# Attention and an MLP in one launch: a new order for caps, one gate and the raw rows of queries and keys

## The diff under test

SyncE's list: the raw rows of the third pair are loaded before the first step, the later raw rows for the first head of a pair stand before the load of the values, and a move waits for the move before it. ScalarE's list: the tanh of block 0's third chunk stands before the high part of block 1's x. VectorE's list: block 0's third gate and the cap of its fourth chunk stand before `lower_sums(4)`; the last block is written out, with the cap of chunk 2 between the gate of chunk 1 and its sums.

```diff
--- before.py
+++ after.py
@@ -435,6 +435,8 @@
             def move_qk(e, p, m):
                 if (e, p) == (1, 1):
                     return
+                if p > 1 + e:
+                    sp.wait_ge(qk_moved[e], 32 * (p - 1 - e))
                 sp.wait_ge(rope_done[e], p)
                 sp.dma_start(qk_b[D:P, e, m, :], qk_a[0:D, e, m, :]).then_inc(qk_moved[e], 16)
                 sp.dma_start(qk_b[0:D, e, m, 0:SIDE], qk_a[D:P, e, m, 0:SIDE]).then_inc(qk_moved[e], 16)
@@ -459,17 +461,17 @@
             def first_half(n, m):
                 if real(n + 1):
                     move_qk(0, n + 1, 1 - m)
+                if n > 0 and real(n + 2):
+                    load_raw(0, n + 2)
                 if real(n):
                     load_v(0, n)
-                if real(n + 2):
-                    load_raw(0, n + 2)
                 if real(n - 1):
                     store_x(0, n - 1)
                 if real(n + 1):
                     move_qk(1, n + 1, 1 - m)
 
             def second_half(n, m):
-                if real(n + 2):
+                if n > 0 and real(n + 2):
                     load_raw(1, n + 2)
                 if real(n):
                     load_w(n, m)
@@ -489,6 +491,8 @@
             load_second(0)
             sp.dma_start(id_f[:], ident).then_inc(id_loaded, 16)
             load_second(1)
+            for e in range(2):
+                load_raw(e, 2)
             for n in range(13):
                 step(n, n % 2)
 
@@ -1113,8 +1117,8 @@
             copy_second_h()
             take_reciprocals(1, 1)
             tanh_softplus(0, 1)
+            tanh_softplus(0, 2)
             x_high_part(1)
-            tanh_softplus(0, 2)
             weights_high(5)
             tanh_softplus(0, 3)
             weights_high(6)
@@ -1293,10 +1297,13 @@
                 nc.vector.tensor_tensor(s[:, :, 2, :], g[:, :, 1, 0, :], s[:, :, 1, :],
                                         ALU.subtract).then_inc(s_made, 1)
 
+            def sums(b, c):
+                sums_of_gates(b, c, slice(0, 2), sums_until(b, c))
+
             def prepare(b, c):
                 gate(b, c)
-                if c < 3:
-                    sums_of_gates(b, c, slice(0, 2), sums_until(b, c))
+                if c < CHUNKS - 1:
+                    sums(b, c)
 
             def split_part(b, c, part):
 
@@ -1378,9 +1385,10 @@
             split(0, 0)
             prepare(0, 1)
             split(0, 1)
+            gate(0, 2)
+            cap(0, 3)
             lower_sums(4)
-            cap(0, 3)
-            prepare(0, 2)
+            sums(0, 2)
             split_part(0, 2, 0)
             weights_low(5)
             split_part(0, 2, 1)
@@ -1410,7 +1418,22 @@
             with dve.Fori(1, NB - 2) as b:
                 one_block(b, True)
             one_block(NB - 2, True)
-            one_block(NB - 1, False)
+
+            end = NB - 1
+            cap(end, 1)
+            sum_y_early(end - 1)
+            split_part(end, 0, 0)
+            sum_y(end - 1)
+            split_part(end, 0, 1)
+            gate(end, 1)
+            cap(end, 2)
+            sums(end, 1)
+            split(end, 1)
+            prepare(end, 2)
+            cap(end, 3)
+            split(end, 2)
+            prepare(end, 3)
+            split(end, 3)
             sum_y_early(NB - 1)
             sum_y(NB - 1)
 
```

## The program it belongs to

```python
q_rot, k_rot = (rotate(q), rotate(k))
scores = scale * np.matmul(q_rot, k_rot.transpose(0, 1, 3, 2))
attn = np.exp(scores - np.max(scores, axis=-1, keepdims=True))
attn = attn / (np.sum(attn, axis=-1, keepdims=True) + 1e-09)
x = ...                     # (attn @ v), tokens by heads and dimensions: (2304, 512)
h = x @ w_in
sp = np.where(h > 20.0, h, np.log1p(np.exp(np.minimum(h, 20.0))))
g = h * np.tanh(sp)
return (g @ w_out).astype(np.float32)
```

## Baseline

| | |
|---|---|
| Median of three runs | 613.63 us |
| The profiled execution: its own time, its span | 615.73 us, 613.5 us |
| TensorE (PE) busy | 604.7 us, 99% |
| VectorE (DVE) busy | 466.3 us, 76% |
| ScalarE (ACT) busy | 402.1 us, 66% |
| GpSimd (POOL) busy | 246.9 us, 40% |
| Granted TensorE clock, mean | 0.997 |
| Chain that ended last: PE, DVE, DMA, ACT | 91%, 3%, 2%, 2% |

### Its profile

How to read it: one execution, slowest core, us unless ns; L and a number is a source line. 1 busy time by engine, 2 the same in 40 slices (tenths; PEclk the granted TensorE clock), 3 DMA queues, 4 the chain that set the end, 5 groups by cost and what they waited for, 6 DMA issues and landing times.

```text
span 613.5 us, 15343 instructions
## 1 busy us (share of the span) xinstructions
PE 604.7 (99%) x6066; PEld 530.9 (87%) x6066; DVE 466.3 (76%) x804; ACT 402.1 (66%) x632; POOL 246.9 (40%) x242
## 2 busy tenths in 40 slices
PE   8999999999999999999999999999999999999996
PEld 5666666666666689999999999999999999999996
DVE  6878878778878788988668678678686587686774
ACT  5978878878878887956564645637556646447360
POOL 2878888898989555301302204004013022040000
PEclk9999999999999999999999999999999999999998
DMA  5677867777666740102102101121021021010000
GB/s 197 180 229 227 257 184 210 226 224 233 203 190 184 209 111 2 35 1 69 35 2 70 34 34 34 34 67 36 0 68 34 0 68 34 26 42 0 34 0 35
DMA packets 44960, 59.19 MB, mean 96 GB/s; under 512 B 4976, under 2 KB 32688, under 8 KB 44912
## 3 DMA queue, kind: packets, MB, share of 16 engines
q1 hardware_dynamic: 44912, 58.54, 32.2%
HBM read 42.60 MB, written 9.51 MB: 85 GB/s over the span
## 4 chain that ended last, share of the span: by engine, by line
PE 91%; DVE 3%; DMA 2%; ACT 2%; issue 1%; POOL 1%; ACTq 0%; SPq 0%; DVEq 0%; POOLq 0%
PE ps_s L797 13%; PE ps_s L723 12%; PE ps_h L877 10%; PE ps_h L879 10%; PE ps_h L878 10%; PE ps_y L891 9%; PE ps_y L890 9%; PE ps_y L892 9%; PE ps_t L765 7%; PE ps_t L783 1%; DMA start_t<-start_in 1%; DMA wout_raw<-qk_in 1%; DVE m_sb L1279 1%; DVE m_sb L1267 1%; POOL wout_raw L596 0%
## 5 line engine op out<-in xcount | busy, mean ns | idle before, releaser
L877 PE MATMUL ps_h<-xb_h,win_hi 128*128 128x256 f32 x576 | 159.9, 278 | 0.5 <-DVE y_sb L1279 0.5
L879 PE MATMUL ps_h<-xb_h,win_lo 128*128 128x256 f32 x576 | 159.6, 277 | 0.0
L878 PE MATMUL ps_h<-xb_l,win_hi 128*128 128x256 f32 x576 | 159.5, 277 | 0.0
L647 POOL TENSOR_TENSOR x_raw<-x_raw,y_sb 128x256 f32<-128x256 f32 x36 | 34.8, 995 | 228.1 <-DMA y_sb<-r_early 130.8
L1074 ACT ACTIVATE m_sb<-m_sb 128x1024 f32<-128x1024 f32 x35 | 37.1, 1061 | 136.3 <-DVE m_sb L1267 136.1
L1177 DVE TENSOR_SCALAR_CACHE_REDUCE minus_s<-ps_s 128x576 f32<-128x576 f32 x144 | 106.0, 753 | 26.5 <-PE ps_s L723 24.2
L877 PEld LDWEIGHTS ps_h<-xb_h,win_hi 128*128 128x128 f32 x576 | 108.3, 188 | 1.2 <-DVE y_sb L1279 0.7
L879 PEld LDWEIGHTS ps_h<-xb_h,win_lo 128*128 128x128 f32 x576 | 108.2, 188 | 0.0
L878 PEld LDWEIGHTS ps_h<-xb_l,win_hi 128*128 128x128 f32 x576 | 108.1, 188 | 0.0
L890 PE MATMUL ps_y<-wout_hi,gh 128*128 128x256 f32 x360 | 102.0, 283 | 2.1 <-DVE gl L1322 2.1
L891 PE MATMUL ps_y<-wout_lo,gh 128*128 128x256 f32 x360 | 102.1, 284 | 0.0
(11 more groups left out here) (107 smaller groups left out, 1272.2 us busy)
## 6 DMA issues: line engine op xcount, KB each, us to landing
raw_b<-qk_in SPq DMA_DIRECT2D x15, 576.0 KB, 4.8
start_t<-qk_in SPq DMA_DIRECT2D x14, 576.0 KB, 5.0
v_st<-v_in SPq DMA_DIRECT2D x32, 160.0 KB, 3.8
x_transposed<-xt SPq DMA_DIRECT2D x64, 72.0 KB, 3.9
x_raw<-x_transposed SPq DMA_DIRECT2D x9, 512.0 KB, 3.9
y_out<-y_sb SPq DMA_DIRECT2D x18, 256.0 KB, 2.1
qk_b<-qk_a SPq DMA_DIRECT2D x29, 144.0 KB, 2.6
win_raw<-w_in SPq DMA_DIRECT2D x16, 256.0 KB, 4.9
```

Of the source, the lines that this page charges most:

```text
L877: nc.tensor.matmul(o, wh, xb_h[:, k, :], start=(k == 0), stop=False)
L878: nc.tensor.matmul(o, wh, xb_l[:, k, :], start=False, stop=False)
L879: mm = nc.tensor.matmul(o, wl, xb_h[:, k, :], start=False, stop=(k == KC - 1))
```

## Forecast, written ahead of the run

The prediction took TensorE, busy 99% of the span, as the bound, so only its waits could shrink: 1.6 (last block) + 0.4 (block 0) + 0.1 (start) = 2.1 us, 613.6 to 611.5 us; range 610.3 to 613.0 in 8 of 10.

## Timing with the edit

Run time went down by 0.64%.

| | before | after |
|---|---|---|
| Median (range), six executions each | 615.25 us (613.61 to 616.16) | 611.08 us (610.44 to 611.58) |
| Ratio after/before, 95% interval | | 0.9936 (0.9918 to 0.9954) |
| Profiled execution: time, span | 615.73 us, 613.5 us | 611.58 us, 609.4 us |
| Mean granted clock of that execution | 0.997 | 1.000 |

The change made the kernel 0.64% faster: 3.9 us by the means, 4.2 us by the medians. The two profiled executions differ by 4.1 us of span, and the two traces say where these went.

The account below looks back on a forecast made before the run.

Parts of the forecast that it names:

- likeliest outcome: Whole kernel: a time within 0.5% of before, chance 0.78, against 0.17 for faster by over 0.5% and 0.05 for slower.
- The cap moved ahead of the sums wins 1.6 us: Last block: chunk 2's cap before chunk 1's sums of gates shrinks TensorE's wait from 2.1 to about 0.5 us.
- Block 0 wins 0.4 us through `t_lo`, not through the earlier gate: Block 0: VectorE's list has no idle time; `t_lo` leaving the overlap with GpSimd (1.49 against 0.95 us) wins some 0.4.
- The raw rows win 0.1 us, as TensorE doesn't wait for the third pair: Start: earlier raw rows feed the third pair, for which TensorE doesn't wait; the second pair's 1.1 us wait stays; 0.1 counted.
- The starting point: Whole kernel before the change: 613.6 us, from which the predicted gain of 2.1 us was taken to reach 611.5.
- The way to more: Start: the 1.1 us wait for the second pair's move goes too, giving 610.4 us; no chance of its own given.

## Afterwards

### Why the prediction's range held and its likeliest outcome did not

The forecast was 611.5 us, 610.3 to 613.0, from a gain of 2.1 us, with 0.78 for a change within 0.5% and 0.17 for faster by more. Measured were 611.08 us, 0.64% faster. Against the 613.63 us that it started from this would be 0.4%; against the kernel before as the six executions have it, it is more.

The main cause: in the kernel before, TensorE waited 2.1 us for the last gate before the last projection. The change takes 1.7 us of this wait, and with it a fall of TensorE's granted clock to half, which stretched the last 48 matmuls by 1.5 us in the profiled execution. With the last block's list alone changed, the last gate came 1.7 us sooner within its block and no execution of ten had the fall; with this list put back into the changed kernel, the 2.1 us were back and the fall was in 5 of 10; with the wait of the old kernel filled by 16 matmuls of no use, the fall was in none of ten. Over all kernels that keep the wait it came in 44 of 82 timed executions (and in the two more that are known by their trace alone), over those without it in none of 26. The wait and its clock are 2.1 to 2.9 of the 4 us; the rest came from block 0 and the start.

Point by point:

- **The cap moved ahead of the sums wins 1.6 us.** Right: the wait shrank from 2.1 to 0.4 us, the last gate came 1.69 us sooner within its block, and with this part alone the mean span fell by 1.5 us. Removing it from the full change costs 1.9 (both without the fall; the two kernels were not timed beside each other).
- **What the wait does to the clock.** This is the term that was missing. The prediction took the projection behind the wait as given, so it put the clock at nothing. The page of before had the hint: the last of its 40 slices shows the clock at 8 where all others have 9, and the mean is 0.997. The fall costs 1.3 to 2.0 us when it comes (mean spans of one kernel with and without it), and it comes about every second time, so it adds 0.6 to 1.0 us to the mean of the kernel before.
- **Block 0 wins 0.4 us through `t_lo`, not through the earlier gate.** The mechanism is right: TensorE's wait for the gate turned into one for `t_lo`, since VectorE's list has no idle time. The size was 0.67, in this pair of traces as in all three traces with the new order against three with the old: 0.55 from `t_lo` at 0.94 us instead of 1.49, and 0.12 because the gate is no longer followed at once by the sums that read it (the next operation starts 1.13 us after it, before 1.25). Why `t_lo` took 1.49 is argued only: it began in the middle of the second of GpSimd's four operations on xb_l, 0.6 us before the third. One that began 1.1 us later in the same work, 0.2 us before GpSimd's next operation, took 1.05, and after the change it began at 253.96, behind the last of them, which ended at 253.77. The Trainium skill, "SBUF — State Buffer", section "Who interferes with whom", says that a VectorE operation with two inputs in SBUF and a GpSimd operation that reads SBUF contend for one port pair, and that whichever comes second waits for the whole of the other. By that rule the cost hangs on where in GpSimd's operation `t_lo` falls, and the gate, with one input in PSUM, is free of it. The trace agrees: 1.49, 1.05 and 0.94 us, with 0.6, 0.2 and nothing left to wait, and 1.21 us for the gate at each place. No run moved `t_lo` alone.
- **The raw rows win 0.1 us, as TensorE doesn't wait for the third pair.** This step failed. The two traces differ by 0.28 us there. The means of five traces with the old list and of three with the new one differ by 0.5 (the second pair's x is copied at 44.72 and at 44.22 us), and the mean spans of the kernel with this part alone and of the one before by 0.8 to 1.1, give or take 0.4. So it is worth more than 0.1, but its size stays open between 0.3 and 1.1 us. The mechanism is seen in part. In the kernel before, the move of the third pair's second head, issued at 31.91, came barely late; in another execution with the same list it took 3.9 us to land and TensorE waited 0.7. The list of waits names no wait there in the kernel before, but the stride does: x of the first and of the second pair are copied 13.34 us apart, with the third pair's scores between, and the next eleven strides are 13.07 to 13.09. With the old list this first stride was 13.34, 13.08, 13.07, 13.66 and 13.95 us in five traces; with the new one 13.08, 13.07 and 13.09 in three. (In the one with 13.66 the list names VectorE for the wait of 0.5 us.) That is 0.3 us in the mean; where the spans' larger difference would lie, no trace shows.
- **The starting point.** The sum was taken from 613.6 us, the median of three executions at 613.61, 613.63 and 616.16, though the profiled one had 615.73. Six have a median of 615.25. The predicted 611.5 us was close to 611.08 since the start was low and the gain too small, 2.1 us against 4.2: two errors that met. That is luck. The way to more that it named, the loss of the 1.1 us wait for the second pair's move, did not happen either: that wait was still 1.2 us.

What the parts give in the mean: last block 1.5 to 1.9, its clock 0.6 to 1.0, raw rows about 1.0, block 0 about 0.6; together 3.7 to 4.5, against 3.9 by the means of six executions each and 4.2 with all 48 of before. The shares of the raw rows and of block 0 are each known to some 0.3 us only. Their sum is 1.6 to 1.7 by the kernel that has both without the last block's list, and 1.2 by the traces (0.5 and 0.67).

### What to carry to other kernels

A wait of TensorE costs its own length and, if the clock falls behind it, part of the work after it at half speed: look at the granted clock of the stretch behind each long wait before you size it. A transfer that lands just in time in one trace is late in others; look for uneven strides in a loop that should be even, and price slack over several executions. In a list without idle time whose end is what the next engine waits for, moving one operation ahead of another gains only what changes in their durations and in the gaps between them.

### What the runs showed of the hardware

The clock fell after an idle stretch of 2.1 us in a stage where TensorE had been busy throughout, but not every time: in 44 of 82 executions, by their mean clock. In the profiled one the fall began 1 us after work had resumed (602.78 to about 603.8) and lasted some 3.4 us, to 607.2; in the three other traces with it, it began 0.5 to 1.2 us after work had resumed. The trace of the kernel with block 0's order alone has the same 2.1 us of idle and a clock of 1.00 behind it. With idle stretches of 0.3 to 0.4 us at the same place (three traces) it never came in 26 executions. Around the wait of 1.1 us near the start, for the move of the second pair, the granted clock before was 1.00 (stretch 16 to 19 us).

A transfer of 144 or 72 KB between partitions landed after 2.1 to 4.3 us within one stretch of 30 us of one execution (that with block 0's order alone); the one of 3.88 us ran while the DMA engines were over 70% busy (32 to 36 us).
